# A two-layer feed-forward kernel: high and low rows of TensorE change places every half unit, and the banks are emptied behind the ELU or the rounding

## What was changed

The high rows do the `second` products of unit u-4 and then the `first` ones of unit u, while the low rows do the `first` ones of unit u and then the `second` ones of unit u-4; both start each unit together, and the lead of seven is gone. Unit 3 has an opening of its own (`alone`). The ELU is done in two halves, and TensorE waits for each half by itself. ScalarE copies the main part out of bank x at every stage but the last (`main_emptier`). `empty`, which holds ScalarE's copies out of the banks, stands behind Relu, Exp and `gate_hi` in layer 2 and behind `round_gate` in layer 1; before, it stood right behind Silu or Exp. `take_tail`, VectorE's part of it, moves behind the ELU, or in front of `gate_low` in layer 1. The final sums, the stores, the preparation of the second layer's input and some taps of the convolution go one period later or so.

```diff
-    LEAD = 7
...
         def main_emptier(s):
-            return 0 if s < NSTAGE - 1 and layer(s) < layer(s + 1) else emptier(s)
+            return 0 if s < NSTAGE - 1 else emptier(s)
 
         def tail_copied(s):
             by = emptier(s)
...
-            todo += [(evac_period(s, 1) + 0.7, 2, store, s) for s in range(NSTAGE) if layer(s) == 1]
+            todo += [(evac_period(s, 2) + 0.2, 2, store, s) for s in range(NSTAGE) if layer(s) == 1]
...
             def gate_hi(u):
-                eng.wait_ge(s_elu, urank(u))
+                eng.wait_ge(s_elu, 2 * urank(u))
                 if u >= NG:
                     eng.wait_ge(s_mm2, u - NG + 1)
...
                         if emptier(s) == 0:
                             tail_from_x(s)
-                            main_from_x(s)
+                        main_from_x(s)
                         from_y(s)
 
             for u in range(LAST_PERIOD + 1):
...
                     else:
                         eng.activation(gate(u), hidden(u), ACT.Relu, scale=-1.0).then_inc(s_relu, 1)
                         eng.wait_ge(s_relu, urank(u))
-                        for s in range(NSTAGE - 1):
-                            if evac_period(s, 0) == u and main_emptier(s) < emptier(s):
-                                main_from_x(s)
                         eng.activation(gate(u), gate(u), ACT.Exp, scale=-1.0).then_inc(s_fn, 1)
-                    empty(u)
                     if after_next(u):
                         gate_hi(u - 1)
+                    if layer(u // NPAIR):
+                        empty(u)
 
...
                 if u < NUNIT and layer(u // NPAIR) == 0:
                     round_gate(u)
+                    empty(u)
...
             def elu(u):
                 e = gate(u)
                 eng.wait_ge(s_fn, u + 1)
-                eng.scalar_tensor_tensor(e, e, -1.0, hidden(u), ALU.add, ALU.max).then_inc(s_elu, 1)
+                for t in range(2):
+                    part = e[:, t * TOK:(t + 1) * TOK]
+                    eng.scalar_tensor_tensor(part, part, -1.0, hidden_part(u, t), ALU.add, ALU.max)\
+                       .then_inc(s_elu, 1)
 
             def end_elu():
                 for t in range(2):
...
-                if u < NUNIT:
-                    take_tail(u)
                 if u == NUNIT - 1:
                     end_elu()
                 elif u < NUNIT and layer(u // NPAIR):
                     elu(u)
+                    take_tail(u)
                     if after_next(u):
                         gate_low(u - 1)
...
-                    if s < NSTAGE - 1 and evac_period(s, 0) == u:
+                    if s < NSTAGE - 1 and evac_period(s, 1) == u:
                         sum_main(s)
-                    if layer(s) == 0 and evac_period(s, 1) == u:
+                    if layer(s) == 0 and evac_period(s, 2) == u:
                         x2_low_a(s)
...
                 if u < NUNIT and layer(u // NPAIR) == 0:
+                    take_tail(u)
                     gate_low(u)
...
-            def hidden_free(u):
+            def hidden_free(u, t):
                 if u in (3, 4):
                     eng.wait_ge(s_fn, u - 2)
                 elif u >= 2:
                     if layer((u - 2) // NPAIR):
-                        eng.wait_ge(s_elu, urank(u - 2))
+                        eng.wait_ge(s_elu, 2 * urank(u - 2) - 1 + t)
                     else:
                         eng.wait_ge(s_fn, u - 1)
 
...
                     eng.wait_ge(s_first1 if l else s_chia, c + 1)
                 if c == 0:
                     eng.wait_ge(s_wih, l * NPAIR + j + 1)
-                hidden_free(u)
+                hidden_free(u, 0)
 
             def gate_ready(v):
                 s, j = divmod(v, NPAIR)
...
                 at_home(2, 1, 2, 3, 4).then_inc(s_hid, 1)
 
 
-
-            def high_rows():
-                for u in range(OPENED, NUNIT + 1):
-                    v = u - LAG
-                    if v >= 0:
-                        s, j = divmod(v, NPAIR)
-                        free = [x_free, y_free, z_free]
-                        gate_ready(v)
-                        for b, bank in enumerate(second_banks(v)):
-                            for n, (_, part, _) in enumerate(bank):
-                                if n == 0 and j == 0:
-                                    free[b](s)
-                                elif n == 0:
-                                    eng.wait_ge([s_x, s_y, s_mm2][b], v)
-                                if b == 0 and n == 2:
-                                    low_ready(v)
-                                    if summed(v):
-                                        differences_ready(v)
-                                if part == "sum":
-                                    sum_ready(v)
-                                last = second(v, HIGH, b, n)
-                                if n == len(bank) - 1:
-                                    last.then_inc([s_highx, s_highy, s_highz][b], 1)
-                                yield
-                    if u == NUNIT:
-                        return
-                    input_ready(u)
-                    for n in range(4):
-                        weights_ready(u, n)
-                        rest_ready(u, n)
-                        last = first(u, HIGH, 0, n, n == 0, False)
-                        if n == 3:
-                            last.then_inc(s_high0, 1)
...
+            def alone(u):
+                input_ready(u)
+                hidden_free(u, 1)
+                for n in range(5):
+                    weights_ready(u, n)
+                    first(u, LOW, 0, n, n == 0, False)
+                    last = first(u, HIGH, 1, n, n == 0, False)
+                last.then_inc(s_row, 1)
+                eng.wait_ge(s_row, 7)
+                for n in range(4):
+                    first(u, LOW, 1, n, False, n == 3)
+                    last = first(u, HIGH, 0, n, False, n == 3)
+                last.then_inc(s_hid, 1)
+
+
+
+            def high_rows(u):
+                v = u - LAG
+                s, j = divmod(v, NPAIR)
+                free = [x_free, y_free, z_free]
+                gate_ready(v)
+                for b, bank in enumerate(second_banks(v)):
+                    for n, (_, part, _) in enumerate(bank):
+                        if n == 0 and j == 0:
+                            free[b](s)
+                        elif n == 0:
+                            eng.wait_ge([s_x, s_y, s_mm2][b], v)
+                        if b == 0 and n == 2:
+                            low_ready(v)
+                            if summed(v):
+                                differences_ready(v)
+                        if part == "sum":
+                            sum_ready(v)
+                        last = second(v, HIGH, b, n)
+                        if n == len(bank) - 1:
+                            last.then_inc([s_highx, s_highy, s_highz][b], 1)
                         yield
-                    for n in range(5):
-                        weights_ready(u, n)
-                        last = first(u, HIGH, 1, n, n == 0, False)
-                        if n == 4:
-                            last.then_inc(s_high1, 1)
-                        yield
-
-            def low_rows():
-                for u in range(OPENED, NUNIT + 1):
-                    v = u - LAG
-                    if v >= 0:
-                        end = v % NPAIR == NPAIR - 1
-                        for b, bank in enumerate(second_banks(v)):
-                            eng.wait_ge([s_highx, s_highy, s_highz][b], v + 1)
-                            for n in range(len(bank)):
-                                done = n == len(bank) - 1
-                                last = second(v, LOW, b, n, end and done)
-                                if done:
-                                    last.then_inc([s_x, s_y, s_mm2][b], 1)
-                                yield
-                    if u == NUNIT:
-                        return
-                    eng.wait_ge(s_high0, u - OPENED + 1)
-                    for n in range(5):
-                        first(u, LOW, 0, n, False, n == 4)
-                        yield
-                    eng.wait_ge(s_high1, u - OPENED + 1)
-                    for n in range(4):
-                        last = first(u, LOW, 1, n, False, n == 3)
-                        if n == 3:
-                            last.then_inc(s_hid, 1)
+                eng.wait_ge(s_low0, u - OPENED)
+                for n in range(4):
+                    first(u, HIGH, 0, n, False, n == 3)
+                    yield
+                eng.wait_ge(s_low1, u - OPENED)
+                for n in range(5):
+                    last = first(u, HIGH, 1, n, False, n == 4)
+                    if n == 4:
+                        last.then_inc(s_hid, 1)
+                    yield
+
+            def low_rows(u):
+                v = u - LAG
```

(52 more changed lines are left out.)

## What the kernel has to compute

```python
def _attn_ref(x, weight):            # x (2, 4096, 192), weight (8, 7)
    w = softmax(weight, axis=-1)     # a causal convolution of 7 taps, its weights by head
    ...
    out = np.einsum('hk,bskhg->bshg', w, x_unf)
    return out.reshape(B, S, D)

def _moe_ref(x, w_in, w_out):        # w_in (192, 2048), w_out (2048, 192)
    h = x @ w_in
    g = h * (1.0 / (1.0 + np.exp(-h)))
    return g @ w_out

def _moe2_ref(x, w_in, w_out):       # the same shapes, other weights
    h = x @ w_in
    g = np.where(h > 0.0, h, np.exp(np.minimum(h, 0.0)) - 1.0)
    return g @ w_out

def reference(...):
    x = _attn_ref(x, weight).reshape(8192, 192)
    x = _moe_ref(x, moe_w_in, moe_w_out)
    return _moe2_ref(x, moe2_w_in, moe2_w_out)
```

## The kernel as it stood

| | before |
|---|---|
| median of 3 (lowest, highest) | 1018.31 us (1017.88, 1018.86) |
| the profiled execution, and its span | 1018.37 us, 1016.2 us |
| TensorE matmul, busy | 1010.3 us (99%), 9256 products |
| VectorE, busy | 798.1 us (79%) |
| ScalarE, busy | 806.9 us (79%) |
| GpSimd, busy | 188.0 us (18%) |
| chain that ended last | TensorE 99% (L977 50%, L944 49%), ScalarE 1% |

### One profiled run, no edit

The page is one execution under the profiler, slowest core; times in us unless marked ns, Lnnn a source line. Parts: engine busy times, 40 slices in busy tenths (PEclk is TensorE's granted clock), DMA queues, the critical chain, the costliest instruction groups (busy, mean ns, idle before and its releaser), DMA issues.

```text
span 1016.2 us, 22457 instructions
## 1 busy us (share of the span) xinstructions
PE 1010.3 (99%) x9256; PEld 1003.8 (99%) x9256; DVE 798.1 (79%) x927; ACT 806.9 (79%) x936; POOL 188.0 (18%) x139
## 2 busy tenths in 40 slices
PE   9999999999999999999999999999999999999998
PEld 8999999999999999999999999999999999999997
DVE  7978778787989867878798876787788987576766
ACT  8887788888877768887978777878797776788785
POOL 0020014333200002443310000333330000033331
PEclk9999999999999999999999999999999999999999
DMA  6521000001000000000100000000001000000000
GB/s 166 145 53 25 1 1 1 17 17 33 17 17 17 18 1 1 17 2 17 33 18 16 17 17 2 1 17 13 21 17 32 1 2 1 1 2 17 17 6 27
DMA packets 23828, 21.46 MB, mean 21 GB/s; under 512 B 6704, under 2 KB 18608, under 8 KB 23728
## 3 DMA queue, kind: packets, MB, share of 16 engines
q1 hardware_dynamic: 23424, 19.64, 7.3%
q10 hardware_dynamic: 304, 0.40, 0.1%
HBM read 13.74 MB, written 6.29 MB: 20 GB/s over the span
## 4 chain that ended last, share of the span: by engine, by line
PE 99%; ACT 1%; issue 0%; ACTq 0%; DVEq 0%; DVE 0%
PE ring L977 50%; PE hid L944 49%; ACT g L529 0%; PE ring L944 0%; ACT L531 0%; ACT wi L433 0%; ACT L521 0%; DVEq L120 0%; ACTq L519 0%; ACT xs L448 0%; ACTq L518 0%; DVE tail L800 0%; ACTq L517 0%; ACT tap L524 0%; ACT tstat L531 0%
## 5 line engine op out<-in xcount | busy, mean ns | idle before, releaser
L944 PE MATMUL hid<-xs,wi 64*128 64x512 f32 x4335 | 865.7, 376 | 0.4 <-ACT xs L448 0.4
L977 PE MATMUL ring<-ghi,wo 64*128 64x512 f32 x3054 | 764.3, 376 | 0.6 <-issue 0.6
L944 PEld LDWEIGHTS hid<-xs,wi 64*128 64x128 f32 x4335 | 703.9, 186 | 3.4 <-issue 1.0
L977 PEld LDWEIGHTS ring<-ghi,wo 64*128 64x128 f32 x3054 | 494.2, 186 | 2.1 <-issue 1.3
L977 PE MATMUL ring<-glo,wo 64*128 64x512 f32 (+1 forms) x1092 | 396.5, 376 | 0.0
L738 DVE TENSOR_TENSOR glo<-g,ghi 128x1024 fp32r<-128x1024 f32 x215 | 263.2, 1224 | 68.0 <-ACT ghi L548 66.1
L417 POOL TENSOR_TENSOR gsum<-glo 128x512 fp32r<-128x512 f32 x124 | 178.5, 1440 | 686.7 <-DVE glo L738 686.7
L977 PEld LDWEIGHTS ring<-glo,wo 64*128 64x128 f32 (+1 forms) x1092 | 203.1, 186 | 0.4
L571 ACT ACTIVATE g<-hid 128x1024 f32<-128x1024 f32 x127 | 129.8, 1022 | 69.0 <-PE hid L944 66.9
L977 PE MATMUL ring<-gsum,wo 64*128 64x512 f32 x472 | 177.5, 376 | 0.0
L548 ACT ACTIVATE ghi<-g 128x1024 fp32r<-128x1024 f32 x128 | 134.9, 1054 | 44.6 <-PE ring L977 43.9
(11 more groups left out here) (75 smaller groups left out, 549.0 us busy)
## 6 DMA issues: line engine op xcount, KB each, us to landing
outT<-main SPq DMA_DIRECT2D x16, 256.0 KB, 2.0
xa<-x_rows SPq DMA_DIRECT2D x15, 259.0 KB, 3.1
stgo<-w_out SPq DMA_DIRECT2D x16, 128.0 KB, 2.4
outT<-tail SPq DMA_DIRECT2D x16, 128.0 KB, 2.3
xb<-x_rows SPq DMA_DIRECT2D x30, 65.5 KB, 2.8
stgi<-w_in SPq DMA_DIRECT2D x13, 128.0 KB, 2.7
stgi<-w_in SPq DMA_DIRECT2D x26, 64.0 KB, 2.6
stgo<-w_out SPq DMA_DIRECT2D x16, 64.0 KB, 2.3
```

What stands on the lines that cost most here:

```text
L944: return eng.matmul(hidden_part(u, t), wt, in_turn(mv), start=start, stop=stop)
L977: return eng.matmul(to, wo[layer(s)][rows, j, k:k + P], in_turn(tile[rows, v % NG, t * TOK:(t + 1) * TOK]), start=rows != LOW and j == 0 a ...
```

## Measured

The edit cost 5.1% of the run time.

The changed kernel takes 1070.03 us (median of 4, 1069.80 to 1070.59) beside 1018.27 us for the kernel before: a ratio of 1.051, 95% interval 1.0498 to 1.0522. It is slower, as forecast, but by twice the forecast amount: 51.8 us, not 25.2.

What follows compares the result with a forecast made beforehand. The prediction took TensorE to bound the kernel, hardly ever waiting. From 1018.3 us before, it added 25.5 us of layer 1 stage-start waits and 1 us of small stalls, less 1.3 us for the lead: 1043.5 us, range 1030 to 1055.

Steps and rivals of the forecast that it cites:

- main mechanism: Layer 1: bank copies behind the rounding start only after the whole old stage, so TensorE stands still; 25.5 us in all.
- the 15 stage starts: Each stage start of layer 1 but the first: TensorE's row halves stand still, 15 x 1.7 = 25.5 us.
- the 1 us allowed: Layer 2: copies behind Exp and the other rounding meet no such wait as in layer 1; 1 us for small stalls.
- the shorter lead: Kernel's ends: high rows no longer start seven products ahead; at most 1.5 us gained, partly repaid by the opening; 1.3 net.
- The wait itself: Layer 1 stage starts: next stage's second bank free 2.25 us after the old stage's end; TensorE stands about 1.7 us.
- The demand: Layer 1 stage starts: TensorE wants its second bank after three products of the next unit, some 0.5 us after stage end.
- the ELU in halves keeps pace: Layer 2: the ELU done in two halves is ready in time for TensorE; only 1 us of small stalls allowed.

## Afterwards

### Why the prediction was wrong, point by point

The forecast was 1043.5 us (1030 to 1055) and the measured time 1070.0. Direction and main mechanism were right; the loss was 51.8 us where 25.2 were forecast. The 26.6 us between them divide, in the profiled execution, into 16.1 us of stalls outside the 15 stage starts (17.1 beside the 1 us allowed), 5.6 us by which the wait at these starts was sized too small, 3.4 us of the clock, and 1.5 us since the shorter lead gave no gain.

**The main cause, as forecast.** The prediction said that in layer 1 the copies out of the output banks would start only when the whole old stage was done and the rounding had passed, and that TensorE's one queue would stand still for it at 15 stage starts. That is what the trace shows, and it is the largest part of the loss. With ScalarE's copies put ahead of the rounding again, and nothing else, the changed kernel takes 1035.3 us instead of 1070.0: 34.7 of the 51.8 us. Put into the kernel before, with the old order of rows, the same place makes 1017.9 into 1039.8 us. With the third bank's copy alone behind the rounding, the changed kernel takes 1046.3 us, 11.0 us more than with none.

**The wait itself was mis-sized: 1.7 us forecast, 2.09 measured.** The sum took a rounding of 1.06 us and two copies of 0.59 and 0.60 us, 2.25 us, against a demand after 0.5 us. In the trace of the changed kernel the old stage ends at 317.18 us, the rounding starts at 317.22, the second copy ends at 319.50 and TensorE starts at 319.65: 2.47 us. The missing 0.22 us are the steps from one instruction to the next and 0.15 us from the copy's end to TensorE's start. The demand was read rightly: three pairs of products follow the old stage's last before the bank is asked for. TensorE's next product then comes 0.29 us later instead of 0.215. 15 x 2.09 (once 1.88) is 31.1 us, not 25.5. A later forecast of the same kind that counted the 0.15 us, for the third bank's copy alone, gave 0.75 us and met 0.76.

**The clock was left out.** Two of the 15 waits were followed by 3.4 us at a granted clock of 0.50, which made the unit 1.69 us longer each time: 3.4 us. With the convolution's end a period earlier it was one of 15 in the profiled execution. Waits of 1.44 and of 0.76 us at the same places were followed by no fall, and neither were 16 waits of 2 us in layer 2. Why two of the 15 and not the others is open.

**The step that failed most: "I allow 1 us of small stalls".** It stood for everything except the 15 starts and the lead, no row was given for it, and it measured 17 us:

- Late inputs, 8.7 us at seven starts. The low rows now begin a unit with the input, 2.6 us (about twelve pairs of products) earlier than the high rows did, counted from the end of the old unit's outputs, and the diff moves the last taps of the convolution a period later. VectorE then has taps, the gate's remainder and the gate's sum ahead of the input's remainder. With the convolution's last steps one period earlier, and nothing else, the kernel takes 1058.9 us instead of 1070.0, and the seven waits are gone (1.7 us of this difference is one fall of the clock less). With the copies ahead of the rounding, putting the taps back to their old periods wins 4.6 us and leaves 3.6 us at the seven starts; with the new order of rows alone they cost 2.8 us, which is the low rows' earlier demand. The prediction looked at the moved rows and at the moved copies, and not at who needs an input earlier because of them.
- Layer 2, 7.9 us: 4.0 at its stage starts and 3.9 where the ELU is late. The prediction said that the ELU in halves keeps pace. Mostly it does. At four of the late units (2.8 us) the trace shows ScalarE preparing the second layer's input just ahead of the Relu. With the small rows of that input moved one period later, beside the other mends, only 1.3 of the 2.8 us were gained; 0.6 us stayed and 0.8 us turned up two units later. So this cause is shown in part only. What ends the wait of 0.05 to 0.45 us at each start of layer 2 wasn't tried on the chip.
- Three more starts, 0.5 us.

**The lead gave nothing.** Forecast was a gain of 1.3 us. The end is indeed 1.95 us shorter, but the opening is 2.15 us longer: there the trace shows TensorE waiting for input weights (0.24 and 0.10 us) and for the second chunk's input (0.16 and 0.30 us), where the kernel before stands once, for 0.58 us. No run tried the opening by itself.

**A part of the change was right.** With TensorE's new order of rows and every copy where it was before, the kernel takes 1053.1 us: VectorE then empties the banks ahead of the ELU, waits about 2.2 us for TensorE to finish the first of them, and each of the 16 starts of layer 2 loses up to 1.99 us, 30.7 us in all. The change puts the copies of both engines behind the ELU or the Exp and gives all main copies to ScalarE; together these moves leave 4.0 us, and no run separates them. In layer 1, putting ScalarE's copies later had the opposite effect because there the instruction in front, the rounding, waits for the end of the whole old stage. The Trainium skill ("TensorE: Matmul & The Clock Gate", architectural detail of the array) says of the queues of ScalarE and VectorE that they are strict first-in-first-out. The trace agrees: with the new order of rows alone, one ELU began only at 441.17 us although its Exp had ended at 438.26, since it stood behind VectorE's 2.18 us of waiting for the bank and three operations on the banks.

**No gain came in the steady part.** TensorE does a pair of products in 0.215 us in the kernel before, and a unit that waits for nothing takes 3.88 us in both kernels. The same page of the Trainium skill (back-to-back issue gap) gives about 216 ns as the gap of an isolated 512-column product at full clock, and about 131 ns for a sustained stream. The trace agrees with the first; no run here shows the second. Even with bank waits and late inputs mended, the new order of rows takes 1025.6 us, 0.74% more than before.

### What to carry to other kernels

Before moving work behind an instruction in an engine's fixed order, ask what that instruction itself waits for: behind one that waits for the end of a stage, a copy that the next stage needs is late by that wait and the whole instruction, however idle the engine is. When two streams change places, list for each the data that it now asks for earlier (inputs and banks) and the data that it now finishes later, and price both sides; an allowance for "small stalls" was the largest error here. Price a hand-over as the sum of durations plus what the trace shows between a copy's end and TensorE's start.

### What the runs showed of the hardware that was not expected

- Of 15 waits that cost 2.09 us each, two were followed by 3.4 us at a granted clock of 0.50, which took another 1.69 us each. Waits of 1.44 us weren't in the one kernel that had them, nor were 16 waits of 2 us at other places. With the convolution's end a period earlier it was one of 15, at another start. What decides it is open.
- In this kernel before, the two streams on the halves of TensorE's rows need their distance. With the high rows seven products ahead the steady units take 3.88 us; with five, where the low rows ask for products that the high rows have only just issued (a product is 0.38 us long and a new pair starts each 0.215 us), nearly every unit loses 0.23 us or more and the kernel takes 1078.6 instead of 1018.3 us. That the wait for a product just issued is what costs is read from the order of the program and these durations; six products weren't tried. The profile shows TensorE busy all the time in both; only the number of products (7880 against 8336 in 900 us) and the weight loads' busy time (708 against 898 us) tell.
